# Fourteen of the last narrow group's weight pieces loaded ahead, into unused columns of the x operands

## The diff under test

In the last group pieces 4, 10, 16, ... 82 of its 112, fourteen in all, no longer pass through the ring. They are loaded during the down unit of the group ahead, one behind every third ring load, into columns 256 to 511 of x_hi and x_lo, which nothing reads any more once that group's up units are done. Each has a semaphore of its own. Their rows in SBUF are two of 1 KB for a partition, where a ring slot has one of 2 KB. The ring carries the other pieces in order, and its nine slots serve them alone.

```diff
--- before.py
+++ after.py
@@ -90,6 +90,11 @@
             pieces += [(u, product, k, a) for product in ORDER[1:-1] for k in range(parts_of(u)) for a in range(2)]
     place = {piece: m for m, piece in enumerate(pieces)}
     NW = len(pieces)
+
+
+    EARLY_W = [NW - NW // NQ + 4 + 6 * i for i in range(2 * NM)]
+    ringed = [m for m in range(NW) if m not in EARLY_W]
+    ring_place = {m: n for n, m in enumerate(ringed)}
 
     by_keys = [nc.dram_tensor(f"by_keys{r}", (32, S // 32, QH, 32), F32).ap() for r in range(NR)]
     w_products = nc.dram_tensor("w_products", (NWQ, P, 2 * KH * P), F32).ap()
@@ -233,6 +238,7 @@
         w1_hi_ready, w1_lo_ready = sem("w1_hi_ready"), sem("w1_lo_ready")
         x_in, x_sum_ready, x_hi_ready, x_lo_ready = sem("x_in"), sem("x_sum_ready"), sem("x_hi_ready"), sem("x_lo_ready")
         w_in = [sem(f"w_in{i}") for i in range(NSLOT)]
+        w_early_in = [sem(f"w_early_in{i}") for i in range(2 * NM)]
         w_stored = [sem(f"w_stored{i}") for i in range(NNEW)]
         w_raw_in, w_sum_ready, w_hi_ready, w_lo_ready = sem("w_raw_in"), sem("w_sum_ready"), sem("w_hi_ready"), sem("w_lo_ready")
         m_done, m_copied, m_added = sem("m_done"), sem("m_copied"), sem("m_added")
@@ -356,6 +362,16 @@
 
             js = slice((j - 1) * KH, j * KH) if raw < NPAIR else slice(j - 1, KC, 2)
             return w_raw[:, js, (i - 1) * P:i * P]
+
+        def early_x(i):
+
+            return (x_hi, x_lo)[i // NM][:, i % NM, :, TN // 2:TN]
+
+        def w_operand(m, part, kc):
+
+            if m in EARLY_W:
+                return early_x(EARLY_W.index(m))[:, part, kc * P:(kc + 1) * P]
+            return w_ring[:, ring_place[m] % NSLOT, part, kc, :]
 
         def whole_w(m):
             return w_sum[:, m % NNEW, 1]
@@ -428,17 +444,26 @@
                     sp.dma_start(w_products[m], w_new[:, m % NNEW].rearrange("p a k f -> p (a k f)").bitcast(F32)
                                  ).then_inc(w_stored[m % NNEW], 16)
 
-            def load_w(m):
-
-                if m >= NSLOT:
-                    sp.wait_ge(m_done, m - NSLOT + 1)
-                elif (m + 1) * KH * P <= NR * S:
+            def load_w(n):
+
+                if n >= NSLOT:
+                    sp.wait_ge(m_done, ringed[n - NSLOT] + 1)
+                elif (n + 1) * KH * P <= NR * S:
                     sp.wait_ge(h_done, (NU1 - 1) * FC)
                 else:
                     sp.wait_ge(h_done, NU1 * FC)
-                wait_stored(sp, w_number(*pieces[m]))
-                sp.dma_start(w_ring[:, m % NSLOT].rearrange("p a k f -> p (a k f)").bitcast(F32),
-                             w_products[w_number(*pieces[m])]).then_inc(w_in[m % NSLOT], 16)
+                w = w_number(*pieces[ringed[n]])
+                wait_stored(sp, w)
+                sp.dma_start(w_ring[:, n % NSLOT].rearrange("p a k f -> p (a k f)").bitcast(F32), w_products[w]
+                             ).then_inc(w_in[n % NSLOT], 16)
+
+            def load_w_early(i):
+
+                wait_product(sp, (NQ - 1) * UG - 2, 4, 1)
+                w = w_number(*pieces[EARLY_W[i]])
+                wait_stored(sp, w)
+                sp.dma_start(early_x(i).bitcast(F32), w_products[w].rearrange("p (a f) -> p a f", a=2)
+                             ).then_inc(w_early_in[i], 16)
 
             def load_w_raw(i):
 
@@ -586,10 +611,14 @@
                 load_w(m)
                 make_w(NU1, 3 + m, 4 + m)
             make_w(NU1, 3 + NSLOT, WB)
-            for m in range(NSLOT, NW):
-                load_w(m)
-                u, product, part, a = pieces[m - NSLOT]
+            early = 0
+            for n in range(NSLOT, len(ringed)):
+                load_w(n)
+                u, product, part, a = pieces[ringed[n - NSLOT]]
                 group = u // UG
+                if u == (NQ - 1) * UG - 1 and n % 3 == 0 and product != 1 and early < 2 * NM:
+                    load_w_early(early)
+                    early += 1
                 if a == 0:
                     continue
                 if is_up(u):
@@ -850,7 +879,10 @@
 
             def piece(u, product, k, a):
                 m, q, i = place[u, product, k, a], u // UG, ORDER.index(product)
-                pe.wait_ge(w_in[m % NSLOT], 16 * (m // NSLOT + 1))
+                if m in EARLY_W:
+                    pe.wait_ge(w_early_in[EARLY_W.index(m)], 16)
+                else:
+                    pe.wait_ge(w_in[ring_place[m] % NSLOT], 16 * (ring_place[m] // NSLOT + 1))
                 if is_up(u):
                     if u % UG == 0 and a == 0:
                         pe.wait_ge(x_lo_ready, q * NM + i + 1)
@@ -885,7 +917,7 @@
                 n, first = width(q), product in (1, 2, 5) and k == 0
                 end = product in (2, 3, 4) and k == parts_of(u) - 1
                 for kc in range(KH):
-                    w_hi, w_lo = w_ring[:, m % NSLOT, 0, kc, :], w_ring[:, m % NSLOT, 1, kc, :]
+                    w_hi, w_lo = w_operand(m, 0, kc), w_operand(m, 1, kc)
                     if is_up(u):
                         moving_hi, moving_lo = x_hi[:, i, kc, 0:n], x_lo[:, i, kc, 0:n]
                     else:
```

## What the kernel has to compute

```
def _moe2_ref(x, w_in, w_out):        # x: 4608 x 512, w_in: 512 x 2048, w_out: 2048 x 512
    h = x @ w_in
    g = h - np.tanh(h)
    return (g @ w_out).astype(np.float32)
```

## The kernel as it stood

| what | value |
|---|---|
| time, median of three | 1403.65 us (1403.23 to 1405.74) |
| the profiled execution's own time | 1404.6 us |
| its span in the profile | 1402.8 us |
| TensorE busy | 1382.3 us, 99% |
| VectorE busy | 770.9 us, 55% |
| ScalarE busy | 704.4 us, 50% |
| DMA, mean over the span | 212 GB/s, queue 67.0% of 16 engines |
| DMA GB/s in the last four of 40 slices | 208, 286, 355, 324 |
| loads of w_ring | 560, 256.0 KB each, median 3.0 us from issue to landing |

### Its profile

How to read it: one execution, slowest core, us unless ns; L and a number is a source line. 1 busy time by engine, 2 the same in 40 slices (tenths; PEclk the granted TensorE clock), 3 DMA queues, 4 the chain that set the end, 5 groups by cost and what they waited for, 6 DMA issues and landing times.

```text
span 1402.8 us, 22806 instructions
## 1 busy us (share of the span) xinstructions
PE 1382.3 (99%) x8516; PEld 1153.0 (82%) x8516; DVE 770.9 (55%) x1093; ACT 704.4 (50%) x1252; POOL 148.7 (11%) x182
## 2 busy tenths in 40 slices
PE   5999999999999999999999999999999999999998
PEld 3888878787787878788988888888888888888898
DVE  5653343535343342524446696568766795668566
ACT  4655555565646465544444445544544454444453
POOL 0001222212122212223500000000000000000000
PEclk9999999999999999999999999999999999999999
DMA  6844666566666664455656777777776877677899
GB/s 245 286 159 127 202 208 191 191 182 210 188 192 206 200 202 114 157 167 164 234 177 195 252 207 239 195 225 236 224 209 194 268 207 224 194 225 208 286 355 324
DMA packets 206126, 296.97 MB, mean 212 GB/s; under 512 B 58304, under 2 KB 79040, under 8 KB 206016
## 3 DMA queue, kind: packets, MB, share of 16 engines
q1 hardware_dynamic: 206016, 295.50, 67.0%
HBM read 239.99 MB, written 55.44 MB: 211 GB/s over the span
## 4 chain that ended last, share of the span: by engine, by line
PE 96%; DMA 2%; DVE 1%; ACT 1%; issue 0%; SPq 0%; ACTq 0%; DVEq 0%
PE y_ps L844 9%; PE y_ps L845 9%; PE y_ps L843 9%; PE y_ps L893 9%; PE y_ps L895 9%; PE y_ps L894 9%; PE h_ps L893 7%; PE h_ps L894 7%; PE h_ps L895 7%; PE h_both L826 6%; PE h_both L828 5%; PE h_both L827 5%; PE at_ps L736 2%; DMA w_ring<-w_products 1%; PE at_ps L694 1%; PE at_ps L716 1%
## 5 line engine op out<-in xcount | busy, mean ns | idle before, releaser
L844 PE MATMUL y_ps<-g_lo,w_out_hi 128*128 128x512 f32 (+2 forms) x640 | 236.5, 370 | 0.0
L843 PE MATMUL y_ps<-g_hi,w_out_hi 128*128 128x512 f32 (+2 forms) x640 | 236.3, 369 | 0.0
L845 PE MATMUL y_ps<-g_hi,w_out_lo 128*128 128x512 f32 (+2 forms) x640 | 235.9, 369 | 0.0
L1326 DVE TENSOR_TENSOR g_lo<-g_all,g_hi 128x512 fp32r<-128x512 f32 (+1 forms) x144 | 92.3, 641 | 261.3 <-ACT g_hi L1022 261.0
L1007 ACT ACTIVATE g_all<-h_both 128x512 f32<-128x512 f32 x112 | 67.1, 599 | 211.1 <-PE h_both L828 211.0
L826 PE MATMUL h_both<-a_hi,up_hi 128*128 128x288 f32 x512 | 158.6, 310 | 5.2 <-DVE a_lo L1287 5.2
L828 PE MATMUL h_both<-a_hi,up_lo 128*128 128x288 f32 x512 | 151.6, 296 | 0.0
L827 PE MATMUL h_both<-a_lo,up_hi 128*128 128x288 f32 x512 | 151.4, 296 | 0.0
L826 PEld LDWEIGHTS h_both<-a_hi,up_hi 128*128 128x128 f32 x512 | 96.7, 189 | 48.8 <-issue 39.8
L845 PEld LDWEIGHTS y_ps<-g_hi,w_out_lo 128*128 128x128 f32 x640 | 120.1, 188 | 19.0
L843 PEld LDWEIGHTS y_ps<-g_hi,w_out_hi 128*128 128x128 f32 x640 | 120.2, 188 | 15.4
(11 more groups left out here) (139 smaller groups left out, 2693.5 us busy)
## 6 DMA issues: line engine op xcount, KB each, us to landing
w_ring<-w_products SPq DMA_DIRECT2D x560, 256.0 KB, 3.0
w_in_raw<-in_moe_w_in SPq DMA_DIRECT2D x30, 1024.0 KB, 5.4
w_products<-w_new SPq DMA_DIRECT2D x112, 256.0 KB, 2.3
v_nat<-in_v SPq DMA_DIRECT2D x16, 640.0 KB, 5.2
kT<-in_k SPq DMA_DIRECT2D x16, 576.0 KB, 4.3
qT<-in_q SPq DMA_DIRECT2D x16, 576.0 KB, 4.5
w_raw<-in_moe_w_out SPq DMA_DIRECT2D x16, 512.0 KB, 4.8
x_raw<-x_layer SPq DMA_DIRECT2D x16, 512.0 KB, 5.9
```

What stands on the lines that cost most here:

```text
L843: nc.tensor.matmul(y_ps[j][:, 0:width1], w_out_hi[:, c, js], gh, start=c == 0, stop=False)
L844: nc.tensor.matmul(y_ps[j][:, 0:width1], w_out_hi[:, c, js], gl, start=False, stop=False)
L845: last = nc.tensor.matmul(y_ps[j][:, 0:width1], w_out_lo[:, c, js], gh, start=False, stop=c == FC - 1)
L1326: nc.vector.tensor_tensor(g_lo1[:, n % 3, 0:width1], g_source(n), g_hi1[:, n % 3, 0:width1].bitcast(F32), ALU.subtract).then_inc(g_lo_read ...
```

## Expected

The prediction took the DMA to bound the last, narrow group as much as TensorE, its nine-slot ring running empty now and then. Sum: 1403.65 - 2.4 (missing matmuls) + 0.1 (VectorE wait) = 1401.3 us, 80% range 1400.6 to 1402.6.

## Measured

Run time stayed within half a per cent, down by 0.14%.

| | before | after |
|---|---|---|
| time, median | 1403.69 us (20 runs, 1402.47 to 1406.4) | 1401.74 us (20 runs, 1399.61 to 1403.86) |
| ratio | | 0.9986, 95% interval 0.998 to 0.9992 |
| the profiled execution's own time | 1404.6 us | 1400.66 us |
| its span | 1402.8 us | 1398.9 us |
| narrow stretch (first to last matmul of 256 columns) | 1305.09 to 1399.94, 94.85 us | 1303.89 to 1396.00, 92.11 us |

The change gains 1.95 us, 0.14%. A pause is counted here from the starts of two matmuls, less 0.114 us. The usual distance is 0.120 us, as lines of the timeline before show (start, modelled duration, matmul), so that each pause is given 0.006 us too long.

A forecast was written before the change was run, and what follows sets the result against it.

The forecast's parts named there:

- The term of 21 missing matmuls: Last group: matmuls 5, 9 and 7 below 44 in three stretches, at 0.114 us each, 2.4 us to be gained.
- All three waits go: Last group: TensorE's three waits for w_ring, 1.8 us in all (1.4 and 0.4), were expected to vanish.
- The wait for VectorE stays: Near the end: the 0.5 us wait, tied to TensorE's own results, stays, perhaps growing by 0.1 or 0.2 us.
- The wide group has room: Group ahead: 3.7 MB moved there, an estimated 60 GB/s more over some 57 us, fits beside 232 GB/s.
- The feared stalls in the wide group: Early loads hold up ring loads: 14 stalls of 0.6 us, 8.4 us lost, 1409.7 us; little weight, slower 0.04.
- The reason given for the pauses: Last group: demand about 384 GB/s against 361 to 394 moved, so DMA bounds it as much as TensorE.
- 384 GB/s: Last group: claimed demand for w at full pace, 256 KB per piece of six matmuls in 0.68 us.
- five sixths: Last group: every sixth of 84 pieces leaves the ring's traffic, so demand falls to 320 GB/s.
- the lookahead grows: Last group: with every sixth of 84 pieces out of the ring, it looks further ahead; no size given.

## Review

### Why the prediction was right, and where its reason fell short

| kernel | traffic in the narrow stretch | reach, pieces | issue to need, us | longest w_ring landing, us | GB/s, 1345 to 1375 us | pauses for w, us | narrow stretch, us |
|---|---|---|---|---|---|---|---|
| before | all | 9 | 5.57 | 7.2 | 362 | 2.31 | 94.85 |
| early loads added, unused | all | 9 | 5.57 | 7.3 | 359 | 2.93 | 95.41 |
| places used, nothing early | all | 9 | 5.57 | 6.0 | 360 | 1.19 | 93.66 |
| places used, nothing early | all | 10 | 6.29 | 6.3 | 361 | 1.36 | 93.84 |
| places used, nothing early | all | 10 or 11 | 6.29 or 7.01 | 7.0, 7.1 | 380, 367 | 0, 0.47 | 92.40, 92.74 |
| six stores cut to 4 of 128 rows | 1.25 MB less | 9 | 5.57 | 5.8 | 361 | 0.31 | 92.51 |
| seven pieces early, then none | 1.8 MB less | 10 or 11, then 9 | 5.57 behind the last | 6.3 | 342 | 1.79 | 94.15 |
| early loads, seven slots | 3.7 MB less | 8.4 | 4.85 or 5.57 | 5.4 | 305 | 2.16 | 94.99 |
| early loads, old reach kept | 3.7 MB less | 9 | 5.57 | 6.1 | 302 | 1.04 | 93.33 |
| the change | 3.7 MB less | 10 or 11 | 6.29 or 7.01 | 5.4 | 308 | 0 | 92.11 |

Here w is the weight operand, a piece is one 256 KB block of it (six matmuls), and the narrow stretch runs from the first to the last matmul of 256 columns. A pause is a stop of TensorE for a piece of about 0.1 us or more by the starts of its matmuls. The reach is how many pieces ahead a load can be issued; "issue to need" is the time that this leaves from the issue of a load to the first matmul of its piece where nothing stops; a landing is the time from issue to the last byte. For the last 20 pieces the reach is nine in the kernels with 10 or 11 too. The pauses, landings and rates are of one profile each.

**The main cause.** The change gains because TensorE no longer waits for pieces of w in the last, narrow group: three pauses, 2.31 us in all, were there before and none is there after, while the stretch from the first to the last matmul of that group went from 94.85 to 92.11 us. Each pause cost a further 0.12 us at the matmul behind it, which together is 2.66 of the 2.74 us. The pauses came because the ring's nine slots leave 5.57 us from the issue of a load to its first matmul and the slowest loads took 7.2 us to land. The change acts on both sides of that comparison: the reach becomes 10 or 11 pieces (6.3 or 7.0 us), as one piece in six needs no slot, and 3.7 MB leave the stretch, so that the longest landing is 5.4 us. With the traffic moved and the old reach kept, 1.04 us of pauses stay; with the longer reach and all traffic kept, 0 and 0.47 us in two profiles. With both there are none. How the gain divides between the two halves is not shown: with the whole traffic and a reach of nine single profiles gave from 1.19 to 2.93 us.

The two sides are not independent, since loads queue behind one another: with the whole traffic the longest landing was 6.0 us at a reach of nine and 7.0 and 7.1 us at 10 or 11. The third pause, at piece 95 of 112, also went although in the changed kernel too a piece there has the old reach of nine. The loads were ahead by then: piece 92 landed 2.4 us before it was needed (0.5 us before the change), and in the kernel after a late load cost 1.2 us of that lead and not a pause.

**The size.** The forecast was 1401.3 us, a gain of 2.4; the measured 1401.74 us is a gain of 1.95 us (ratio 0.9986, 0.998 to 0.9992, so 1.1 to 2.8 us), inside the range and within 0.2%. The term of 21 missing matmuls at 0.114 us, 2.4 us, stands against 2.66 us by the starts of the matmuls: the count was read well, its price should have been 0.12 us, which gives 2.5. The real gain by the runs lies below both. The difference between the trace's 2.74 us and the runs' 1.95 lies within their interval and was not traced further.

**All three waits go: right.** None is left in the trace after.

**The wait for VectorE stays: right, but it did not grow** by the 0.1 us that the sum gave it. It was 0.5 us before and is 0.5 us after.

**The wide group has room: right.** From 1245 to 1305 us its traffic goes from 228 to 273 GB/s, 45 more where some 60 were estimated, and TensorE does not pause. The early loads by themselves, with nobody reading them, changed the time by nothing that can be measured (ratio 1.0001, 0.9992 to 1.0009). The feared stalls in the wide group did not come.

**The reason given for the pauses fell short.** The step was: the group asks for 384 GB/s, the DMA moves 361 to 394, so the DMA bounds the stretch, and the demand falls to five sixths; that the lookahead grows stood beside it with no part in the sum. The 384 GB/s came from the 44 matmuls counted in a 5 us slice, which include those that had begun before it. By their starts the matmuls are 0.12 us apart, a piece takes 0.72 us, and the group asks for 364 GB/s. The DMA can do more than that: where loads are late they land 0.65 us apart, about 400 GB/s (an estimate from 256 KB in that time), and before the change the lead of the landings grew from 0.04 us at piece 23 to 1.5 us at piece 48, with the whole traffic. So the ring's own demand does not outrun the DMA; it leaves it little to catch up with. The five sixths hold: 303 GB/s by this count, and 302 to 308 in the three profiles with all fourteen pieces loaded early.

If demand alone were the matter, any ring would do once it had fallen. But with the fourteen pieces loaded early and a ring of seven slots, 2.16 us of pauses stood in the narrow group at 305 GB/s and a DMA share of 0.92, below full, and the kernel took 1406.9 us against 1403.35, slower than before the change. The other way round, the whole traffic passed with 0 or 0.47 us of pauses once the reach was 10 or 11 pieces. What had to be compared is the landing of single loads with the time from issue to need; the mean rate says too little.

**What makes single loads late** is seen in the traces and was tested only in part. The first pause before stood at a load issued right behind two stores of y; with the bytes of six stores taken out 0.31 us of pauses was left of 2.31. The other two followed another kind of transfer, which the profile of the kernel before lists as

```profile
q8 instruction: 69, 1.13, 0.3%
```

The trace has these packets of 16 KB one by one, each busy for about 1 us. Those at 1331.66 and 1384.77 us were followed 2.5 and 2.2 us later by a load that landed 2.1 and 1.9 us behind its predecessor in place of 0.65 us, and there TensorE paused. Of the 22 pauses over 0.1 us in the nine profiles that have any, 15 stand 2.2 to 3.0 us behind such a packet (some of these behind stores as well), the other seven 5.7 to 7.7 us behind the issue of two stores. No run here moves these packets, so that they are the cause is not shown. The kernel after has five of them between 1320 and 1380 us too, and no pause.

The Trainium skill, HBM Reference, Specifications (TRN2), says that a core that streams alone gets well above its share of about 358 GB/s. This case's single core agrees: with the fourteen pieces loaded in their turn the DMA moved 380 GB/s over 30 us. The 362 GB/s seen in the same 30 us before is no limit of the DMA but about what the ring asks for.

**What stays open.** Whether the 16 KB transfers delay the loads is not tested, nor why a late load costs more in one execution than in another. Kernels with the same reach of nine and the whole traffic had pauses from 1.19 to 2.93 us in single profiles, so the shares of the two halves are not told apart; that with a reach of 10 or 11 they are smaller (0 to 0.47 us) than in any of those is what the profiles bear. By time alone, the kernel with only the traffic moved (ratio 0.9995, 0.9986 to 1.0004) isn't told from no change, and the one with only the reach is in one of two measurements (0.9992, 0.9981 to 1.0002, and 0.9987, 0.9978 to 0.9997). The times do not follow the pauses closely either: the kernel with a reach of ten had 1.36 us of pauses in its profile and a ratio of 0.9986 (0.9974 to 0.9997), the same as the change.

### What to carry to other kernels

A ring that feeds an engine is sized by its slowest landing, and the time to compare it with is not slots times the engine's time for one, but what is left of it when the slot has come free: the time from a load's issue to its first use. Here nine slots of 0.72 us left 5.57 us, 0.9 us less than 6.5. Pauses stood where the longest landing was above that time (5.8 to 7.3 us against 5.57, 6.31 against 6.29, 5.4 against 4.85), hardly any where it was about equal (7.0 and 7.1 against 6.29 or 7.01, depending on the piece), and none at 5.4 against 6.29 or 7.01. Where a stage about halves the engine's time (here from 1.36 to 0.72 us for a piece) the same slots reach half as far. When such a stage pauses, compare the longest landing with that time first, and look for idle memory that can hold a few pieces, which both adds reach and lets their traffic go earlier. To read a pace, take the starts of instructions; the count of a short slice includes those that run into it. Where spans scatter by more than the effect, compare the stretch on which the change acts, from its first instruction to its last.

### What the runs showed of the hardware that was not expected

- At a full DMA share the rate isn't one number: 359 to 362 GB/s over 30 us in five kernels at shares of 1.01 or 1.02, 367 at 1.04, and 380 at 1.06. The ring asks for 364 here; 380 stood where it was catching up, and late loads landed 0.65 us apart, about 400 GB/s by their 256 KB.
- Transfers of 16 KB on the queue named instruction, busy for about 1 us, stood 2.2 to 3.0 us ahead of 15 of 22 pauses; that they cause them is not tested.
- A load of 256 KB landed in 3.0 us as the median of the whole kernel, in 4.9 us in the narrow stretch before, and 7.2 us at the longest; 1.25 MB less of stores brought the longest to 5.8 us.
- Writing the early pieces as rows of 1 KB, not 2 KB, showed no cost: from 1245 to 1310 us of the changed kernel those to x_hi and x_lo landed in 3.5 and 3.7 us as medians, the ring's in 3.5 us.
